# Moving constants, turns, bound loads, last waits and weight pieces between engines in an attention and two-level expert kernel

**Profiler page.** How to read it: one execution, slowest core, us unless ns; L and a number is a source line. 1 busy time by engine, 2 the same in 40 slices (tenths; PEclk the granted TensorE clock), 3 DMA queues, 4 the chain that set the end, 5 groups by cost and what they waited for, 6 DMA issues and landing times.

```text
span 883.9 us, 13882 instructions
## 1 busy us (share of the span) xinstructions
PE 850.9 (96%) x4608; PEld 719.4 (81%) x4609; DVE 365.2 (41%) x936; ACT 275.7 (31%) x624; POOL 202.5 (23%) x213
## 2 busy tenths in 40 slices
PE   6999987999999999999999999999999999999996
PEld 3666666998998998998998998998887877777775
DVE  6777635222222222222222222223567442544861
ACT  4788810110110110110110110112334453554761
POOL 5557632032031031031031041042112101101110
PEclk9999998999999999999999999999999999999999
DMA  9954169807007007006000005002222634455831
GB/s 176 207 131 103 34 227 364 309 0 239 0 0 239 0 0 238 0 0 238 0 0 0 0 1 190 0 9 100 76 93 89 229 109 157 158 175 165 305 117 46
DMA packets 89950, 99.98 MB, mean 113 GB/s; under 512 B 53102, under 2 KB 53102, under 8 KB 89904
## 3 DMA queue, kind: packets, MB, share of 16 engines
q1 hardware_dynamic: 87664, 92.84, 34.2%
q0 software_dynamic: 2240, 6.58, 1.9%
HBM read 66.94 MB, written 33.26 MB: 113 GB/s over the span
## 4 chain that ended last, share of the span: by engine, by line
PE 89%; ACT 3%; issue 2%; DVE 2%; ACTq 1%; DMA 1%; SPq 0%; POOL 0%; POOLq 0%; DVEq 0%
PE ps L1322 30%; PE ps L1335 29%; PE ps L1471 9%; PE ps L1459 6%; PE ps L1222 3%; PE ps L1246 3%; PE ps L1232 3%; ACT w_hi L753 2%; PE ps L1206 2%; PE ps L1448 1%; PE ps L1402 1%; DVE tally L1051 1%; PE ps L1442 1%; DMA qk<-in_q_dram 1%; PE ps L1257 1%
## 5 line engine op out<-in xcount | busy, mean ns | idle before, releaser
L1322 PE MATMUL ps<-xt,w_hi 128*128 (+1 forms) x1008 | 258.7, 337 | 9.5 <-DVE ht_lo L988 7.2
L758 ACT ACTIVATE ht_hi<-ps 128x384 fp32r<-128x384 f32 x128 | 62.9, 492 | 435.0 <-PE ps L1322 435.0
L1322 PEld LDWEIGHTS ps<-xt,w_hi 128*128 128x128 f32 x1008 | 184.0, 189 | 12.6 <-DVE ht_lo L988 7.8
L1322 PE MATMUL ps<-xt,w_lo 128*128 (+1 forms) x504 | 169.7, 337 | 0.0
L1335 PE MATMUL ps<-w_hi,ht_hi 128*128 128x512 f32 x384 | 151.1, 393 | 0.0
L1335 PE MATMUL ps<-w_hi,ht_lo 128*128 128x512 f32 x384 | 150.2, 391 | 0.0
L1335 PE MATMUL ps<-w_lo,ht_hi 128*128 128x512 f32 x384 | 150.1, 391 | 0.0
L988 DVE SCALAR_TENSOR_TENSOR ht_lo<-ps,ht_hi 128x384 fp32r<-128x384 f32 x128 | 71.2, 557 | 185.4 <-ACT ht_hi L758 185.4
L1041 DVE SCALAR_TENSOR_TENSOR y<-ps,pn,y 128x512 f32 (+1 forms) x84 | 63.1, 751 | 159.4 <-PE ps L1335 159.4
L644 POOL TENSOR_SCALAR w_hi<-raw 128x4096 fp32r<-128x4096 f32 x7 | 25.4, 3634 | 327.0 <-PE ps L1335 318.1
L1322 PEld LDWEIGHTS ps<-xt,w_lo 128*128 128x128 f32 x504 | 95.3, 189 | 0.0
(11 more groups left out here) (156 smaller groups left out, 998.9 us busy)
## 6 DMA issues: line engine op xcount, KB each, us to landing
raw<-in_moe_w_dram SPq DMA_DIRECT2D x48, 1024.0 KB, 5.7
sorted_x<-fill SPq DMA_DIRECT2D x8, 3096.0 KB, 17.6
xs<-sorted_x SPq DMA_DIRECT2D x17, 258.0 KB, 2.7
qk<-in_k_dram SPq DMA_DIRECT2D x16, 192.0 KB, 3.9
qk<-in_q_dram SPq DMA_DIRECT2D x16, 192.0 KB, 4.1
v_own<-in_v_dram SPq DMA_DIRECT2D x16, 192.0 KB, 3.0
v_near<-in_v_dram SPq DMA_DIRECT2D x16, 120.0 KB, 2.9
v_near<-in_v_dram SPq DMA_DIRECT2D x16, 40.0 KB, 3.3
```

What stands on the lines that cost most here:

```text
L758: a_.activation(ht_hi[:, f, :], ps[:, f % 2, 0:CH], ACT.Relu).then_inc(h_hi, 1)
L1322: last = t_.matmul(ps[:, f % 2, 0:CH], w[hf][:, d, fc], x_flat[:, x], start=(d == 0 and z == 0), stop=(d == DT - 1 and z == 2))
```

**Starting point.**

| what | value |
|---|---|
| median of 3 runs | 885.73 us (884.10 to 886.99) |
| time of the profiled execution | 885.61 us |
| its span | 883.9 us |
| TensorE (PE) busy | 850.9 us, 96% |
| VectorE (DVE) busy | 365.2 us, 41% |
| ScalarE (ACT) busy | 275.7 us, 31% |
| GpSimd (POOL) busy | 202.5 us, 23% |
| chain that ended last, TensorE's share | 89% |
| 60 to 90 us, in attention: PE, DVE, ACT, POOL busy | 30.00, 23.14, 26.65, 21.53 us |
| 110 to 150 us, start of the dense experts: PE busy | 30.48 of 40 us, clock 0.91 |
| VectorE idle before its last `xt` of the drain, at 115.97 us | 3.65 us |
| the last output tile: scaling on ACT, indirect write by POOL, end of the span | 0.69 us ACT at 876.84, 0.98 us POOL at 878.43, end 883.9 |

**Task.**

```python
def reference(**kwargs):
    # 2 batches, 8 heads, 768 positions, head size 64; local window 96, 8 global keys
    attn_out = _attn_ref(**attn_kwargs)          # biased, masked softmax attention
    x = np.ascontiguousarray(attn_out.transpose(0, 2, 1, 3)).reshape(B * S, H * D)
    x = _moe_ref(x=x, **moe_kwargs)              # 4 dense experts, 1536 x 512 -> 1024 -> 512
    return _moe2_ref(x=x, **moe2_kwargs)         # 8 routed experts, one for each row

def _moe_ref(x, domain_probs, w1, w2):
    p = domain_probs / (domain_probs.sum(-1, keepdims=True) + 1e-09)
    for e in range(E):
        h = np.maximum(x @ w1[e], 0.0)
        out += p[:, e:e + 1] * (h @ w2[e])
```

**Change tried.**

`few_tables` is called in the drain, at its third turn, and no longer between the first chunk's hidden units and its rows. TensorE turns Q and K right behind turning P, ahead of mixing. The high part of the 20 pieces of the first dense weights moves from ScalarE to GpSimd, which made the low part already. The loads of the two bounds go from SyncE's queue to ScalarE's, with a semaphore of their own. In the routed experts ScalarE reads a tile bound once and not twice. The last waits, for the output rows' writes, go from GpSimd to SyncE.

```diff
     @block.sync
     def _(sp):
-        sp.dma_start(n64[:, 0:1], n_local.rearrange("(a b) -> a b", a=1).broadcast_to([P, 1])).then_inc(small_in, 16)
-        sp.dma_start(n64[:, 1:2], n_global.rearrange("(a b) -> a b", a=1).broadcast_to([P, 1])).then_inc(small_in, 16)
...
         for_routed(sp, expert)
+        end = sp.value_load(tile_at[0:1, ER:ER + 1], min_val=TT, max_val=MOST)
+        wait_apart(sp, xs_in, end * 16 + 32)
+        wait_apart(sp, out_written, end * 16 + 16)
     @block.gpsimd
...
+                if i == 0:
+                    pool.wait_ge(w_in[0], 32)
+                g_.tensor_scalar(hi, src, 1.0, 1.0, ALU.mult, ALU.mult).then_inc(piece_hi, 1)
                 pool.wait_ge(piece_hi, i + 1)
                 x = g_.tensor_tensor(lo, src, hi.bitcast(F32), ALU.subtract)
...
         for_routed(pool, expert)
-        end = pool.value_load(tile_at[0:1, ER:ER + 1], min_val=TT, max_val=MOST)
-        wait_apart(pool, xs_in, end * 16 + 32)
-        pool.wait_ge(out_written, end * 16 + 16)
     @block.scalar
...
-            i = (g - PIECE_FROM) * NT + n
-            if 0 <= i < PIECES and n < NT:
-                if i == 0:
-                    act.wait_ge(w_in[0], 32)
-                src, hi = (x[:, :, :].rearrange("p a c -> p (a c)")[:, first_piece(i)] for x in (raw0, w_hi[0]))
-                a_.activation(hi, src, ACT.Copy).then_inc(piece_hi, 1)
...
+        act.dma_start(n64[:, 0:1], n_local.rearrange("(a b) -> a b", a=1).broadcast_to([P, 1])).then_inc(limits_in, 16)
+        act.dma_start(n64[:, 1:2], n_global.rearrange("(a b) -> a b", a=1).broadcast_to([P, 1])).then_inc(limits_in, 16)
...
-            elif more:
-                a = act.value_load(tile_at[0:1, bass.ds(e, 1)], min_val=1, max_val=MOST)
-                wait_apart(act, yr, a + 1)
-            routed_tiles(act, e, tile, [lambda i=i: part_hi(e + 1, 1 - par, i) for i in range(PARTS)] if more else ())
+            routed_tiles(act, e, tile, [lambda i=i: part_hi(e + 1, 1 - par, i) for i in range(PARTS)] if more else (),
+                         lambda a: wait_apart(act, yr, a + 1))
     @block.vector
...
         def body(g, n, last):
+            if last and n == NT + 2:
+                few_tables()
...
         dve.sem_inc(y_added, CT)
-        few_tables()
         for c in range(CHUNKS):
...
     @block.tensor
...
             if at is not None:
                 turn_p(at)
+            if n < NT and not last:
+                pe.wait_ge(qk_copied, TURNS * (g + 1) + n)
+                turn(g + 1, (g + 1) % 2, n)
             at = back(g, n, LAG_MIX)
             if at is not None:
                 mix(at)
-            if n < NT and not last:
-                pe.wait_ge(qk_copied, TURNS * (g + 1) + n)
-                turn(g + 1, (g + 1) % 2, n)
```

More of the change, by code:

```diff
@@ L215, in attention_and_experts @@
     small_in = sem("small_in")
+    limits_in = sem("limits_in")
     filled = sem("filled")
@@ L405, in for_routed, with routed_tiles @@
         expert(ER - 1, 1, False)
-    def routed_tiles(eng, e, tile, parts=()):
+    def routed_tiles(eng, e, tile, parts=(), free=None):
         if isinstance(e, int) and e == 0:
@@ L419, in routed_tiles @@
         a = eng.value_load(tile_at[0:1, bass.ds(e, 1)], min_val=1, max_val=MOST - 1)
+        if free is not None:
+            free(a)
         b = eng.value_load(tile_at[0:1, bass.ds(e + 1, 1)], min_val=1, max_val=MOST)
@@ L922, in invert, with few_tables @@
             v_.reciprocal(rinv[:, 1, par, cols], rinv[:, 0, par, cols]).then_inc(inverted, 1)
+        def few_tables():
+            dve.wait_ge(consts, 3)
+            v_.tensor_copy(first_of[:, :], few_i[:, 0:ER])
+            v_.tensor_copy(steps_of[:, :], few_i[:, ER:ER + TT])
+            v_.tensor_copy(base_of[:, :], few_i[:, ER + TT + 1:2 * ER + TT + 1])
+            then(v_.tensor_copy(tile_no[:, :], few_i[:, 2 * ER + TT + 1:]))
+            then(v_.tensor_scalar(tally[:, 0, :], first_of[:, :], -float(TT), float(TT * ER), ALU.mult, ALU.add))
+            dve.wait_ge(small_in, 48)
+            then(v_.tensor_reduce(probs_sum[:, 0, :], probs[:, :, :], AX.X, ALU.add))
+            then(v_.tensor_scalar(probs_sum[:, 0, :], probs_sum[:, 0, :], EPS, None, ALU.add))
+            then(v_.reciprocal(probs_sum[:, 1, :], probs_sum[:, 0, :]))
+            then(v_.tensor_tensor(pn[:, :, :].rearrange("p e t -> p t e"), probs[:, :, :],
+                                  probs_sum[:, 1, :].unsqueeze(2).to_broadcast([P, TT, E]), ALU.mult))
         def body(g, n, last):
+            if last and n == NT + 2:
+                few_tables()
             if n == 0 and g >= 1:
@@ L996, in _ @@
         then(v_.tensor_copy(rel_f[:, :], rel_i[:, :].bitcast(U32)))
-        dve.wait_ge(small_in, 32)
+        dve.wait_ge(limits_in, 32)
         v_.tensor_copy(nf[:, 0:2], n64[:, :].bitcast(U32)[:, 0:4:2])
@@ L1016, in _ @@
         flag = dve.value_load(narrow_i[0:1, 0:1], min_val=0, max_val=1)
+        done = steps[0]
         with dve.If(flag == 1):
@@ L1026, in _ @@
             wide_pairs(dve, wide_body)
+            steps[0] = done
+            few_tables()
             dve.sem_inc(h_lo, 2)
@@ L1042, in add_rows @@
                                     in1=row, op0=ALU.mult, op1=ALU.add).then_inc(y_added, 1)
[L1044 to L1057, removed]
         def first_rows(c, t):
```

**Estimate beforehand.** The prediction took TensorE to bound the kernel nearly everywhere (96% busy), so only its gaps count. Sum: 885.7 - 8.3 (dense start) - 0.6 (start) - 0.2 (last waits) + 0.2 (attention) = 876.8 us, range 874.3 to 880.5.

**Effect.** The kernel now needs 1.5% less time.

The kernel after takes 872.94 us (median of 4 runs, 871.13 to 873.82) where the one before takes 886.06 us beside it: ratio 0.9852, 95% interval 0.9829 to 0.9875, so 13.1 us less. The forecast was 876.8 us with a range of 874.3 to 880.5. The profiled execution took 873.06 us with a span of 871.1 us.

What follows compares the result with a forecast made beforehand.

Steps and rivals of the forecast that it cites:

- the reads in the routed experts: Routed experts: the prediction names no such reads and its sum has no term for them.
- the order within attention: Attention: Q and K turned earlier by one mixing, about 0.6 us; no gain expected, 0.2 us of loss counted.
- the last waits: End of the kernel: the last waits were said to bring 0.2 us.
- The 0.6 us of the start: Kernel start: bound loads leave SyncE's queue, K and Q start 0.86 us earlier; 0.6 us counted, as the flag may bound.
- The main cause: Dense start: GpSimd's low part holds VectorE's 8.77 us tally write and TensorE stands 5.57 us; 8.3 us removed with slow matmuls.
- 5.57 us of wait: Dense start: TensorE stands while output rows and the second chunk's low parts queue behind the tally write; taken as removed.
- 2.70 us of slow matmuls: Dense start: after the wait, 24 matmuls take 6.87 us where later 24 cost 4.17; the excess is taken as removed.
- a loss of 0.2 us: Attention: the earlier turn of Q and K uses up the bank's slack, shorter than 0.6 us, though ScalarE's piece goes.
- The worry about VectorE's copy: Attention, in the slower case: TensorE waits about 0.5 us for the copy in each of 14 three-block groups, 7 us.
- That ScalarE's pieces stand ahead of the copy: Attention: VectorE's copy stands behind ScalarE's piece, which goes, so only 0.2 us of loss is counted.

**Why the forecast had the way right and the size wrong.**

The forecast was a gain of 8.9 us, 876.8 us with a range of 874.3 to 880.5. The kernel took 872.94 us, a gain of 13.1 us, outside the range. The steps that failed are the terms that the sum had at nothing or nearly nothing: the reads in the routed experts, the order within attention, and the last waits. The 0.6 us of the start did not come.

**The main cause held.** The forecast put the gain on VectorE's small constant write at the dense start, held for 8.77 us by GpSimd's pass over the first weights' low part (8.94 us), with TensorE's wait of 5.57 us behind it. The kernel after with the constant tables put back alone took 879.3 us against 872.94, and the write took 8.76 us again. The kernel before with nothing moved, but GpSimd's pass started behind the first output row, took 878.1 us against 886.2, and the write took 0.17 us. This is the main cause of the measured outcome: 6.4 of the 13.1 us.

The Trainium skill, SBUF — State Buffer, section "SBUF: two separate sides", calls the port pair that VectorE and GpSimd share "an **exclusive lock**, not a bandwidth split", taken for the whole instruction by whichever starts first. The runs agree: GpSimd's pass started 0.19 us ahead of the write, and the write ended 0.03 us behind it. The rule is about VectorE operations in a two-port mode or with two SBUF inputs; that the tally write ran in such a mode no row shows. The row writes, which read PSUM, were not held: three took 2.07 us with no pass beside them, and 2.22 us in the kernel after beside the end of GpSimd's high part and the start of its low part.

**Its size was right only where the clock stayed high.** The dense start was counted as 5.57 us of wait and 2.70 us of slow matmuls, 8.3 us in all, both taken as removed. In the profiled run of the kernel after the stretch gave 6.60 us. The wait went, but a low clock came elsewhere: the second chunk's 48 matmuls took 10.19 us and not 8.34, with a granted clock of 0.60 in the first 3.7 us, behind a gap of 2.33 us that the kernel before had too and passed at full clock. So 1.85 us of the 2.70 came back in that run. It is not a fixed price of the change: in three kernels with the same dense start (the bound read twice, the turns behind mixing, the pieces on ScalarE) the clock stayed high there and the stretch took 24.93 to 25.37 us, 8.3 to 8.8 us less than the 33.71 of the kernel before (up to 0.6 us of it from a shorter gap at the chunk's start).

**The reads in the routed experts were left out of the sum.** This is the largest miss: 3.9 us. The forecast did not price the bound that ScalarE reads once and not twice. With the second read put back alone the kernel took 876.43 us, 3.5 us more, and TensorE's wait for ScalarE's hidden part was 4.7 us, not 1.2. ScalarE is 31% busy, but at each expert it passes from scaling the last tile through the reads and the first weight parts to the hidden part that TensorE waits for. With one read more, that way takes 2.14 us and not 1.59, 0.55 us in each of six experts. The kernel before already showed a wait of 5.1 us in all.

**The order within attention was not neutral.** The forecast had "within attention I expect nothing" and a loss of 0.2 us; the stretch gave 2.04 us. TensorE was taken to be bound by its matmuls because it showed 30.00 of 30 us busy. But its chain has 0.37 us for two transpositions behind mixing and, in four blocks out of six, 0.22 us behind P's turns, so part of a busy engine's time hung on the order of its own groups. With the turns put back alone the period of a pair was 12.41 us, against 12.09, and the kernel took 875.16 us. The worry about VectorE's copy was right in kind: the early turn waits for it by 0.18 us once in a pair, not 0.5 us once in three blocks. That ScalarE's pieces stand ahead of the copy was right too: with the early turn kept and the pieces back on ScalarE these waits grew to 0.23 and 0.45 us and the period to 12.62.

**The start gave nothing.** The forecast had 0.6 us here, for K and Q issued 0.9 us earlier. They were issued earlier (0.85 and not 1.77 us), but TensorE's first transposition came only 0.29 us earlier (6.59 and not 6.88), while the bounds, issued at the same times as before but now beside K and Q, reached VectorE 0.47 us later (5.59 and not 5.12). The branch flag came 0.43 us later with them (9.95 and not 9.52), and the first score 0.26 us later. In all six profiled kernels with the loads moved the first score starts at 11.08 to 11.16 us, in the two without at 10.90 and 10.93. That the flag is what held the first score was not tested alone.

**The end gave 1.4 us, not 0.2.** With the last waits put back on GpSimd alone the kernel took 874.73 us, and the stretch behind the last write's start was 6.27 us, not 4.08; some 0.8 us of that may be a slower landing of the write.

**Given back.** This was in no term of the forecast: between the dense and the routed experts the profiled run of the kernel after lost 0.89 us, with a granted clock of 0.62 from 663.0 to 667.5 us, where the kernel before had 1.00 in the same work. This stretch took 7.66 us in the kernel before too, when GpSimd's pass was held back, and 6.56 us in the kernel after with the bound read twice, so it goes with no edit, and why the clock fell there in some runs is open. Six terms with their signs: +0.3 - 2.0 - 6.6 + 0.9 - 3.9 - 1.4 = -12.7 us, and the two spans differ by 12.8.

**What to carry to other kernels.**

Where a tiny instruction of VectorE takes microseconds, look which instruction of GpSimd ends with it; moving either one apart from the other frees whatever queues behind. Price every line of a change in the stage where it runs: reads of registers from memory on an engine that is idle two thirds of the time cost nearly their full length (0.55 us of the chain for a read here) when that engine's chain is what the busiest one waits for. A busy share of 100% is no floor either: compare what the same group of instructions costs in the chain in different neighbourhoods.

**What the runs showed of the hardware.**

- The place of the low clock changed from run to run, and it makes single profiles differ by 1 to 3 us. The second dense chunk's 48 matmuls took about 10.0 us (start to the next group) in three kernels: the kernel after, the kernel before with GpSimd's pass held back, and the kernel after with the last waits on GpSimd. They took 8.4 to 8.5 us in the kernels after with the bound read twice, with the turns behind mixing and with the pieces on ScalarE; TensorE's instructions are the same there. The length of the gap ahead of the chunk does not order them: the low clock came behind gaps of 2.33, 2.40 and 1.84 us, and did not behind 2.30 (kernel before), 2.18, 1.77 and 1.74 us. Why it falls in some runs stays open.
- The first pair took 9.63 to 12.57 us over these runs, its matmuls being slower in some (four scoring matmuls 1.23 us in the kernel before, 0.70 us in the same kernel with GpSimd's pass held back), though the windows show a granted clock of 1.00 there in both. What slows them is open.
- The two-transposition turn costs 0.15 us less behind other transpositions than behind mixing in four blocks of six, and 0.04 us more in one. Why was not tested.
